# First block's products with v in full fp32, tile by tile, masks in pairs, part of the normalisation on GpSimd

**Profile.** How to read it: one execution, slowest core, us unless ns; L and a number is a source line. 1 busy time by engine, 2 the same in 40 slices (tenths; PEclk the granted TensorE clock), 3 DMA queues, 4 the chain that set the end, 5 groups by cost and what they waited for, 6 DMA issues and landing times.

```text
span 1099.2 us, 18390 instructions
## 1 busy us (share of the span) xinstructions
PE 1081.9 (98%) x5920; PEld 960.0 (87%) x5920; DVE 719.1 (65%) x1757; ACT 778.6 (71%) x1370; POOL 674.3 (61%) x831
## 2 busy tenths in 40 slices
PE   7998999999999999999999999999999999999998
PEld 6888999999888888888888888888888888899998
DVE  6986778877576877683758676755666766433422
ACT  6997797978677878684858786866676766455543
POOL 4667677777566567665565666664655554466564
PEclk9999999999999999999999999999999999999999
DMA  4224443554534444435333344343433222344442
GB/s 152 68 63 136 138 133 111 153 153 134 152 105 119 112 117 120 129 107 148 111 109 121 110 113 118 114 142 112 117 110 104 81 80 74 111 136 126 127 128 88
DMA packets 76848, 128.62 MB, mean 117 GB/s; under 512 B 8656, under 2 KB 26064, under 8 KB 76752
## 3 DMA queue, kind: packets, MB, share of 16 engines
q1 hardware_dynamic: 76464, 127.24, 39.9%
q10 hardware_dynamic: 288, 0.20, 0.1%
HBM read 122.68 MB, written 4.72 MB: 116 GB/s over the span
## 4 chain that ended last, share of the span: by engine, by line
PE 92%; DVE 4%; ACT 2%; issue 1%; POOL 1%; DMA 0%; SPq 0%; ACTq 0%; DVEq 0%; POOLq 0%
PE bank L838 23%; PE bank L840 23%; PE bank L839 23%; PE scores L803 7%; PE turned L815 5%; PE pv L832 3%; PE pv L833 3%; PE bank L882 2%; PE turned L813 1%; DVE top L628 1%; DVE prob L643 1%; PE pv L830 1%; DMA k_raw<-k_in 0%; PE bank L803 0%; PE pv L827 0%
## 5 line engine op out<-in xcount | busy, mean ns | idle before, releaser
L416 POOL TENSOR_TENSOR w_lo<-w_raw,w_hi 128x512 fp32r<-128x512 f32 x320 | 413.2, 1295 | 188.3 <-ACT w_hi L498 183.6
L838 PE MATMUL bank<-x_hi,w_hi 128*128 128x512 f32 (+1 forms) x640 | 239.4, 374 | 1.5 <-DVE g_lo L704 0.6
L838 PE MATMUL bank<-g_hi,w_hi 128*128 128x512 f32 (+1 forms) x640 | 238.2, 372 | 0.1
L498 ACT ACTIVATE w_hi<-w_raw 128x512 fp32r<-128x512 f32 x320 | 199.7, 625 | 53.2 <-PE bank L840 53.1
L840 PE MATMUL bank<-x_hi,w_lo 128*128 128x512 f32 (+1 forms) x640 | 236.0, 369 | 0.0
L839 PE MATMUL bank<-x_lo,w_hi 128*128 128x512 f32 (+1 forms) x640 | 235.9, 369 | 0.0
L840 PE MATMUL bank<-g_hi,w_lo 128*128 128x512 f32 (+1 forms) x640 | 235.9, 369 | 0.0
L839 PE MATMUL bank<-g_lo,w_hi 128*128 128x512 f32 (+1 forms) x640 | 235.6, 368 | 0.0
L628 DVE TENSOR_REDUCE top<-scores 128x1 f32<-128x576 f32 x132 | 99.9, 757 | 107.2 <-PE scores L803 106.0
L520 ACT ACTIVATE p_hi<-turned 128x640 fp32r<-128x640 f32 x144 | 101.7, 706 | 74.6 <-PE turned L815 72.5
L504 ACT ACTIVATE prob<-scores,edge 128x576 f32<-128x576 f32 x132 | 97.8, 741 | 66.5 <-DVE edge L636 65.5
(11 more groups left out here) (74 smaller groups left out, 1736.1 us busy)
## 6 DMA issues: line engine op xcount, KB each, us to landing
w_raw<-weights SPq DMA_DIRECT2D x320, 256.0 KB, 2.7
k_raw<-k_in SPq DMA_DIRECT2D x64, 288.0 KB, 2.8
v_raw<-v_in SPq DMA_DIRECT2D x64, 160.0 KB, 2.2
yT<-y_out SPq DMA_DIRECT2D x12, 256.0 KB, 3.2
q_raw<-q_in SPq DMA_DIRECT2D x15, 192.0 KB, 2.9
q_raw<-q_in SPq DMA_DIRECT2D x16, 160.0 KB, 2.9
q_raw<-q_in SPq DMA_DIRECT2D x16, 128.0 KB, 2.8
q_raw<-q_in SPq DMA_DIRECT2D x16, 96.0 KB, 2.7
```

What stands on the lines that cost most here:

```text
L416: nc.gpsimd.tensor_tensor(w_lo[:, slot], w_raw[:, slot], f32(w_hi[:, slot]), ALU.subtract).then_inc(w_lo_ready, 1)
L498: nc.scalar.activation(w_hi[:, slot], w_raw[:, slot], ACT.Copy).then_inc(w_hi_ready, 1)
L838: nc.tensor.matmul(out, w_hi[:, slot, i], moving_hi, start=first, stop=False)
```

**Starting point.**

- median of 3 runs: 1100.96 us (1100.47 to 1101.03)
- the profiled execution: its own time: 1101.04 us
- its span in the profile: 1099.2 us
- PE busy: 1081.9 us (98%)
- ACT, DVE, POOL busy: 778.6, 719.1, 674.3 us
- granted TensorE clock: 1.00

**Computes.**

```python
# q, k, v: (4, 8, 576, 64); tau = 0.02
scores = q @ k^T / 8
scores = where(scores >= rowmax(scores) - tau, scores, -1e9)
attn = exp(scores - rowmax(scores)); attn /= sum(attn) + 1e-9
x = (attn @ v) as 2304 tokens x 512
h = x @ w_in                              # 512 -> 2048
x = (h * clip(h + 3, 0, 6) / 6) @ w_out   # 2048 -> 512
h = x @ w_in2
y = (relu(h) ** 2) @ w_out2
```

**Patch.**

- In the first block the transposed tile is copied once, in fp32, into storage that y_part and x_raw/y_out use later. There is no p_lo, no v_hi or v_lo there, and no correction.
- Each tile is multiplied by v as soon as it is copied: five products in full fp32 of 128 columns. v_raw is 128 wide with zeros in the other head's half, so both heads of a pair sum up in one bank, and the x1 parts are made straight from that bank.
- Row maxima and masks of the first block go in pairs of tiles. GpSimd normalises tiles t with t % 3 of 1 or 2, ScalarE the others. The ring of probability tiles has 6 places for 4.
- The first three weight units are split at ticks 10, 13 and 16; LEAD and START_TICKS move. `keep_busy` makes 1 product per tick where it made 8 (none in a tick with a product with v).
- In the other blocks the products with v take p_hi ahead of p_lo, and the copy of p_hi goes ahead of the split of q.

```diff
-PROBS = 4
+PROBS = 6
...
+POOL_TILES = [t for t in range(len(TILES)) if JOBS[TILES[t].job].block == 0 and t % 3 in [1, 2]]
+COPY_TILES = [t for t in range(len(TILES)) if JOBS[TILES[t].job].block == 0 and t % 6 in []]
+LEAD_HEADS = 2 * sum(job.block == 0 for job in JOBS)
...
-LEAD = HEAD_TILES + 5
+LEAD = HEAD_TILES + 8
 TICKS = LEAD + len(BLOCKS) * SLOTS + 1
-START_TICKS = [HEAD_TILES + ahead for ahead in (1, 2, 4)]
+FIRST_UNITS = [10 + 3 * unit for unit in range(3)]
+START_TICKS = [HEAD_TILES + ahead for ahead in (-1, 5, 6)]
...
-TOP = later(SCORE, 0, 0)
-EXPO = later(TOP, 0, 0)
-MASK = later(EXPO, 0, 0)
+TOP = later(SCORE, 0, 0, (-1, 0))
+EXPO = later(TOP, 0, 0, (1, 0))
+MASK = later(EXPO, 1, 0, (-1, 0))
...
-CORR = later_head(VALUE, 1, 0)
+CORR = later_head(VALUE, 0, 0)
...
+VALUE_TILES = [LOWER[t] + [1, 2][0] + t % 2 * 1 for t in range(HEAD_TILES)]
+SPLIT_V = [2 if h < 2 else VALUE[h - 2] + choose(FINAL_TILE[h-2], 4, 1) for h in range(HEADS)]
...
-        v_raw = [sb(f"v_raw{x}", [P, FULL + 1, D]) for x in range(2)]
+        v_raw = [sb(f"v_raw{x}", [P, FULL + 1, P]) for x in range(2)]
...
+        def wait_turned(engine, t):
+
+            if t in COPY_TILES:
+                engine.wait_ge(copied, COPY_TILES.index(t) + 1)
+            elif t < HEAD_TILES:
+                engine.wait_ge(p_hi_ready, t + 1 - sum(c < t for c in COPY_TILES))
+            else:
+                engine.wait_ge(p_lo_ready, t + 1 - HEAD_TILES)
+
+        def wait_normal(engine, t):
+
+            if t in POOL_TILES:
+                engine.wait_ge(pool_prob_ready, POOL_TILES.index(t) + 1)
+            else:
+                engine.wait_ge(prob_ready, t + 1 - sum(p < t for p in POOL_TILES))
...
+        p_lead = [store[:].rearrange("p a c -> p (a c)")[:, 0:(FULL + 1) * BLOCKS[0]].rearrange("p (k q) -> p k q", q=BLOCKS[0])
+                  for store in (y_part, rest)]
+
+        def p_lead_of(t):
+            return p_lead[TILES[t].x][:, :, TILES[t].part * P:TILES[t].part * P + P]
...
+            def lead_normalise(t):
+                i = t % PROBS
+                pool.wait_ge(rinv_ready, t + 1)
+                pool.wait_ge(flat_ready, t + 1)
+                nc.gpsimd.tensor_scalar(prob[:, i], prob[:, i], rinv[:, i:i + 1], flat[:, i:i + 1], ALU.mult,
+                                        ALU.add).then_inc(pool_prob_ready, 1)
...
-            def lead_x(chunk):
-                pool.wait_ge(x1_hi_ready, chunk + 1)
-                nc.gpsimd.tensor_tensor(x1_lo[:, chunk, 0:BLOCKS[0]], x_raw[:, chunk % 2, 0:BLOCKS[0]],
-                                        f32(x1_hi[:, chunk, 0:BLOCKS[0]]), ALU.subtract).then_inc(lead_x1, 1)
...
+                if t < HEAD_TILES:
+                    act.wait_ge(turn_ready, t + 1)
+                    h = 2 * TILES[t].job + TILES[t].x
+                    if h >= 2 and t == FIRST_TILE[h]:
+                        act.wait_ge(pv_ready, h - 1)
+                    nc.scalar.activation(p_lead_of(t), turned_as(t, slice(0, P + FULL * P)),
+                                         ACT.Copy).then_inc(p_hi_ready, 1)
+                    return
...
-                act.wait_ge(x_raw_ready, 1 + max(h for h in range(HEADS) if JOBS[h // 2][:2] == (n, a)))
-                if n:
-                    act.wait_ge(slot_done, (n - 1) * SLOTS + UNITS + FC)
+                if n == 0:
+                    act.wait_ge(pv_ready, 2 * a + 2)
+                    nc.scalar.activation(x1_hi[:, a, 0:BLOCKS[0]], pv[:, 0:BLOCKS[0]], ACT.Copy).then_inc(x1_hi_ready, 1)
+                    return
+                act.wait_ge(x_raw_ready, 1 - LEAD_HEADS + max(h for h in range(HEADS) if JOBS[h // 2][:2] == (n, a)))
+                act.wait_ge(slot_done, (n - 1) * SLOTS + UNITS + FC)
...
                 if tick < LEAD:
-                    if tick == LEAD - 6:
-                        for unit in range(3):
-                            upper_unit(unit)
-                    for h in CORR_AT[tick]:
-                        correction(h)
+                    for h in SPLIT_Q_AT[tick]:
+                        upper_q(h)
                     for t in UPPER_AT[tick]:
-                        upper_prob(t)
+                        if t not in COPY_TILES:
+                            upper_prob(t)
                     for t in EXP_AT[tick]:
                         exponent(t)
                     for h in SPLIT_V_AT[tick]:
-                        upper_v(h)
-                    for h in SPLIT_Q_AT[tick]:
-                        upper_q(h)
+                        if h >= LEAD_HEADS:
+                            upper_v(h)
+                    for t in NORM_AT[tick]:
+                        if t not in POOL_TILES:
+                            normalise(t)
+                    for chunk in CHUNK_AT[tick]:
+                        upper_x(chunk)
+                    for h in CORR_AT[tick]:
+                        if h >= LEAD_HEADS:
+                            correction(h)
+                    if tick in FIRST_UNITS:
+                        upper_unit(FIRST_UNITS.index(tick))
                     for h in SPLIT_K_AT[tick]:
                         upper_k(h)
-                    for chunk in CHUNK_AT[tick]:
-                        upper_x(chunk)
-                    for t in NORM_AT[tick]:
-                        normalise(t)
...
             def lower_prob(t):
-                dve.wait_ge(p_hi_ready, t + 1)
-                if t < HEAD_TILES:
-                    nc.vector.tensor_tensor(parts_of(t, p_lo, slice(0, FULL + 1)), turned_as(t, slice(0, P + FULL * P)),
-                                            f32(parts_of(t, p_hi, slice(0, FULL + 1))),
-                                            ALU.subtract).then_inc(p_lo_ready, 1)
-                    return
...
+                source = x_raw[:, a % 2] if n else pv
+                nc.vector.tensor_tensor(x1_lo[:, a, 0:BLOCKS[n]], source[:, 0:BLOCKS[n]],
...
                 if tick < LEAD:
-                    for t in TOP_AT[tick]:
+                    for t in TOP_AT[tick][:1]:
                         row_maximum(t)
                         threshold(t)
-                    for h in ADD_AT[tick]:
-                        add_halves(h)
                     for t in SHARE_AT[tick]:
                         share(t)
-                    for chunk in CHUNK_AT[tick]:
-                        if chunk >= PAIRS - 1:
-                            lower_x(chunk)
+                    for t in TOP_AT[tick][1:]:
+                        row_maximum(t)
+                        threshold(t)
                     for t in LOWER_AT[tick]:
-                        lower_prob(t)
+                        if t in COPY_TILES:
+                            copy_prob(t)
+                        elif t >= HEAD_TILES:
+                            lower_prob(t)
                     for t in MASK_AT[tick]:
                         mask(t)
+                    for chunk in CHUNK_AT[tick]:
+                        lower_x(chunk)
...
+            def tile_times_v(t):
+
+                h = 2 * TILES[t].job + TILES[t].x
+                x, size = h % 2, slice(TILES[t].part * P, TILES[t].part * P + P)
+                wait_turned(pe, t)
+                if t == FIRST_TILE[h]:
+                    pe.wait_ge(v_loaded[x], 16 * (h // 2) + 16)
+                    if x == 0 and h:
+                        pe.wait_ge(x1_ready, h // 2)
+                for j in range(FULL):
+                    nc.tensor.matmul(pv[:, size], v_raw[x][:, j], p_lead[x][:, j + 1, size],
+                                     start=(x == 0 and j == 0 and t == FIRST_TILE[h]), stop=False)
+                last = nc.tensor.matmul(pv[:, size], v_raw[x][0:REM, FULL], p_lead[x][0:REM, 0, size], start=False,
+                                        stop=(x == 1 and t == FINAL_TILE[h]))
+                if t == FINAL_TILE[h]:
+                    last.then_inc(pv_ready, 1)
+
             def times_v(h):
                 job, x = JOBS[h // 2], h % 2
                 size = slice(0, job.length)
-                pe.wait_ge(p_lo_ready, FINAL_TILE[h] + 1)
-                pe.wait_ge(v_lo_ready, h + 1)
-                if h:
-                    pe.wait_ge(x_raw_ready, h)
-                if job.block == 0:
-                    for part in (p_hi, p_lo):
-                        nc.tensor.matmul(pv[:, size], v_st[0:REM, x, FULL], part[0:REM, x, 0, size],
-                                         start=(part is p_hi), stop=False)
+                pe.wait_ge(p_hi_ready, FINAL_TILE[h] + 1 - len(COPY_TILES))
+                pe.wait_ge(v_lo_ready, h - LEAD_HEADS + 1)
+                if h > LEAD_HEADS:
+                    pe.wait_ge(x_raw_ready, h - LEAD_HEADS)
                 else:
-                    nc.tensor.matmul(pv[:, size], v_st[:, x, FULL], p_hi[:, x, 0, size], start=True, stop=False)
+                    pe.wait_ge(x1_ready, PAIRS)
                 for j in range(FULL):
```

(99 more changed lines are left out.)

19 lines of the change are left out of this document (7 added, 12 removed).

**Forecast.** It took ScalarE and VectorE as the first block's pacers, TensorE as the limit for 1000 us behind it; 9.5 us from 24 tiles and 2 us at the block's end made 11.5 us off: 1089.5 us, range 1083 to 1096.

**Outcome.** The kernel now needs 1.2% more time.

The changed kernel takes 1114.27 us (median of 4 runs, 1113.76 to 1114.87) against 1100.83 us before: the ratio is 1.0123, 95% interval 1.0111 to 1.0135, so 13.4 us slower. The profiled execution took 1113.83 us.

The account below looks back on a forecast made before the run.

Parts of the forecast that it names:

- The relief of VectorE and ScalarE: First block, per tile: 0.82 us subtraction off VectorE, two thirds of 0.86 us off ScalarE, about 2.1 us left on either.
- The step that failed: First block's 24 attention tiles: 2.65 us for a tile with waits, 0.4 us less each, 9.5 us in all.
- TensorE's term: First block, per tile: five full-precision products 1.2 to 2 us; with scores, transposes, one filler 2.5 us or a little more.
- The last 2 us, from the end of the block: End of the first block: last pair reaches gated products without copy and addition, products done tile by tile: 2 us off.
- The rival named for the slower side, a falling clock: First block without filler: granted clock halves for half the tiles, 5 us each, adding 28 us: 1118 us; slower's chance 0.08.
- GpSimd's normalisation: First block: each priced at most like GpSimd's 1.44 us subtraction of equal width; GpSimd's total at most 2.7 us.

**Why the prediction was wrong.**

It forecast 1089.5 us, 11.5 us faster; the measured time is 13.4 us slower. The main cause is the pairing of maxima and masks: put back to one tile at a time, with the products with v moved to suit and everything else of the change left in, the kernel takes 1100.77 us instead of 1114.27, and pairing alone in the old kernel takes it from 1100.7 to 1136.4 us.

- **The relief of VectorE and ScalarE was right in size and worth nothing.** The prediction took 0.82 us of subtraction and two thirds of a 0.86 us normalisation off them for each tile and came to 2.1 us for either. From 50 to 60 us VectorE is busy 5.45 us in ten and ScalarE 6.56 at 3.5 us for a tile, 1.9 and 2.3 us. Neither is full any more, and what each still does stands in a chain of waits.
- **The step that failed: the pace was worked out as the load of the fullest engine, with 0.15 us for waits.** The prediction said 2.65 us for a tile; it was 3.63 over six tiles. The diff had put the odd tile's maximum ahead of the even tile's mask on VectorE. That maximum needs the odd scores, which stand in TensorE's order behind two sets of transposes, and between these lies a copy out of the only turned buffer. The next scores need the mask. This ring is 7.01 us for a pair, of which TensorE works 5.79; 0.87 us of the rest is the copy and 0.35 the mask. With single masks two tiles take 5.83 us: 1.2 us for a pair, some 14 us for the block by this sum. Measured, the price of pairing is 13.5 us between the two kernels' times, 11.3 us of it by the first copy out of a gated product in the profiled executions.
- **TensorE's term was taken too low to leave a gain.** The prediction put VectorE and ScalarE as the pacers before and TensorE at "2.5 us or a little more". That sum was short in itself: in the trace before, scores (0.53), transposes (0.64) and one filler (0.23) are 1.4 us for a tile, so the products with v, priced at 1.2 to 2 us, make it 2.6 to 3.4 and not 2.5. They took 1.30 us, and even tiles' scores 0.79 in place of 0.53; a tile is 2.9 us of TensorE. With single masks the block therefore runs at TensorE's pace, and 1.25 us more in six tiles, mostly a wait for the read-out of the one bank in which both heads sum up, make it 3.125 us, against 3.04 before, above the 2.65 that the prediction needed. The filler that was taken out was replaced by real work of nearly the same length. The Trainium skill, "FP8 and Floating Point Precision", section "TensorE Precision Notes", gives true fp32 four passes through the array. The rows agree: four products of 128 columns take 0.89 us in a row, 0.22 each, about as long as one 512-column filler of fp32r parts at 0.23.
- **The last 2 us, from the end of the block, did not come.** From the last tile's scores to the end of its products with v were 14.0 us before (75.65 to 89.6) and are 15.1 after (87.0 to 102.1); to the subtraction on VectorE that makes the low part of this output for the gated products they were 15.7 and are 15.8. The addition and its copy are gone, but the last tiles' transposes come in pairs with the copy's wait between them, and each tile's 1.3 us of products follows alone.
- **The rival named for the slower side, a falling clock, is real and small.** The prediction gave it 28 us. In the changed kernel the scores still ran at the 1.2 GHz level at 20 us, and the granted clock was 0.53 and 0.61 from 42 to 46 us. With filler put into the waits the scores were at the 2.4 GHz level by 11.5 us, the granted clock stayed at 1.00 and the kernel took 1112.0 us: 2.3 us less, what the clock costs net of the filler's own time.
- **The full fp32 products as the main cause are ruled out.** With all five and no pairs the kernel takes 1100.8 us, the time of before. They do lengthen the ring: with three of five left out, which leaves the first block's output incomplete, and the pairs kept, the time fell by 9.4 us to 1104.9 us, where a cost per tile in full would have been 16 us.

A first repair, the odd tile's scores ahead of the transposes with masks still in pairs, made it worse, 1130.1 us. The even tile's exponential stands behind two copies in ScalarE's order, so the pair is closed there too; waits for GpSimd's split of q (4.6 us in three) and a lower clock came on top.

What stays open: the 1.6 us that come back after the first block (1.7 us with single masks, so pairing isn't their cause); what a second buffer for the transposed tile would do to the copy's wait with the pairs kept; whether single masks with filler at the start would be faster than before; and what a kernel with single masks and fewer products would gain without its late v loads and its falling clock. With single masks and three of five products left out it took 1096.7 us and not the 1087 to 1092 that were expected if TensorE's work set the pace.

**What to carry to other kernels.**

Where engines run fixed orders and feed each other through one or two buffers, the busy time of the fullest engine is only a floor. Before pricing a reordering, write down one turn of each ring, engine by engine in the new order, from the release of a buffer to its next release; here nearly all of that sum, 7.0 us for two tiles, could have been had from durations in the trace before; only the price of the fp32 products was open. And when filler is replaced by work, add up the new work on that engine first: time held by filler is not spare if the work that follows is as long.

**What the runs showed of the hardware.**

- GpSimd's normalisation of 128 x 576 fp32, multiply and add with a factor and an offset for each partition, took 0.83 us, about as long as ScalarE's 0.86; its subtraction of two tiles of equal width takes 1.44, and the same subtraction took VectorE 0.76. The prediction priced this normalisation at no more than 1.44 us, a loose bound. The Trainium skill, "GPSIMD Engine Reference", section "Engine selection", says that GpSimd is about half as fast as VectorE with two inputs and near line rate with one; 1.44 against 0.76 agrees with the first, and 0.83 against 1.44 goes the way of the second.
- TensorE can be busy for 4.00 us of 4 and at half pace: from 42 to 46 us after the change its row shows no idle time at all, and in that row the granted clock of 0.53 and 0.61 is the only sign. At the start, up to 20 us, the granted clock reads 1.00 and only the matmuls' durations, 0.68 us against 0.43, tell it.
